# The end of a pipelined kernel: the last m on VectorE, acc_a split around acc_b, and the last store in two

### What is the reference?

```python
x = attn_ref(x, weight).reshape(8192, 192)   # causal 7-tap filter along the sequence, softmaxed taps per head
h = x @ w_in1                                # 192 -> 2048
x = (h * sigmoid(1.702 * h)) @ w_out1        # 2048 -> 192
h = x @ w_in2
Pn = a[0] + a[1]*h + a[2]*h*h + a[3]*h*h*h
Q = 1.0 + abs(b[0])*abs(h) + abs(b[1])*h*h
out = (Pn / (Q + 1e-6)) @ w_out2
```

### What does the change do?

The last duo's m is made by VectorE in two halves of 512 columns each, and GpSimd skips it; the two halves of g follow. TensorE takes the last duo as acc_a unit 0, acc_b units 0 and 1, acc_a unit 1, where it took acc_b and then acc_a. ScalarE copies the last acc_a, where VectorE did. The last half of the rows is stored as columns 0 to 127 and then 128 to 191, each when its copy is done, where one store waited for both copies.

```diff
--- before.py
+++ after.py
@@ -197,7 +197,7 @@
         w1_hi = sem("w1_hi"); w1_lo = sem("w1_lo"); w1_lo_first = sem("w1_lo_first"); w2_hi = sem("w2_hi"); w2_lo = sem("w2_lo")
         d1_nhi = sem("d1_nhi"); d1_nlo = sem("d1_nlo"); d1_hi = sem("d1_hi")
         ident_cleared = sem("ident_cleared"); ident_ready = sem("ident_ready")
-        inverse_root = sem("inverse_root"); y_b_added = sem("y_b_added"); root_ready = sem("root_ready"); abs_ready = sem("abs_ready"); halo_cleared = sem("halo_cleared")
+        last_m = sem("last_m"); inverse_root = sem("inverse_root"); y_b_added = sem("y_b_added"); root_ready = sem("root_ready"); abs_ready = sem("abs_ready"); halo_cleared = sem("halo_cleared")
         setup_dve = sem("setup_dve"); setup_act = sem("setup_act")
         h1_ready = sem("h1_ready"); g1_ready = sem("g1_ready"); g1_used = sem("g1_used"); g1_b_used = sem("g1_b_used")
         g1_nhi_ready = sem("g1_nhi_ready"); g1_low_first = sem("g1_low_first")
@@ -233,9 +233,6 @@
         def negated(v):
 
             return live(v) and v >= TOTAL - DUOS
-
-        def m_of(v):
-            return ab if last(v) else m
 
         def downs2_a(n):
 
@@ -361,9 +358,12 @@
             dst = out_rows[bass.ds((TILES - 1) * NT, NT), :].rearrange("(j p) d -> p j d", p=P)
             sp.wait_ge(y_ready, 4 * TILES - 2)
             sp.dma_start(dst[:, 0::2, :], y_out[:, 0::2, :]).then_inc(y_stored, 16)
+
+            sp.wait_ge(y_last, 1)
+            sp.dma_start(dst[:, 1::2, 0:P], y_out[:, 1::2, 0:P]).then_inc(y_stored, 16)
             sp.wait_ge(y_last, 2)
-            sp.dma_start(dst[:, 1::2, :], y_out[:, 1::2, :]).then_inc(y_stored, 16)
-            sp.wait_ge(y_stored, 16 * (TILES + 1))
+            sp.dma_start(dst[:, 1::2, P:D], y_out[:, 1::2, P:D]).then_inc(y_stored, 16)
+            sp.wait_ge(y_stored, 16 * (TILES + 2))
 
 
         @block.tensor
@@ -403,9 +403,9 @@
                 f, rows = 2 * d + k, slice(l.lo_row, l.lo_row + DB)
                 return mm(banks[:, k, :], up_b_lo[rows, f * P:(f + 1) * P], l.x_b[rows, p, :], start=False, stop=True)
 
-            def down_a(v):
-
-                for k in range(2):
+            def down_a(v, units=range(2)):
+
+                for k in units:
                     f = 2 * (v % DUOS) + k
                     done = mm(L2.acc_a[:], L2.down[:, f, 0:P], L2.g[:, v % 3, k, :], start=f == 0, stop=f == STEPS - 1)
                 return done
@@ -598,9 +598,16 @@
 
                     for _ in range(2):
                         mm(L1.acc_a[:], ident[:], xt_a[:, HALO:], start=True, stop=True)
-                ahead = 1 if n == TOTAL + 1 else 0
-                downs_b(n, downs2_b(n)[ahead:])
-                downs_a(n, downs2_a(n)[ahead:])
+                if n == END:
+
+                    pe.wait_ge(last_g2, 1)
+                    down_a(TOTAL - 1, (0,))
+                    downs_b(n, downs2_b(n))
+                    down_a(TOTAL - 1, (1,)).then_inc(g2_a_used, 1)
+                else:
+                    ahead = 1 if n == TOTAL + 1 else 0
+                    downs_b(n, downs2_b(n)[ahead:])
+                    downs_a(n, downs2_a(n)[ahead:])
                 if n == TOTAL:
 
                     up_alone(n + 1)
@@ -792,6 +799,8 @@
                     act.wait_ge(y_transposed, 2 * (TILES - 1))
                     y_b_half(0, True)
                     y_b_half(1, True)
+                    act.wait_ge(g2_a_used, TOTAL)
+                    fn(y_a[:], L2.acc_a[:], ACT.Copy, scale=-1.0).then_inc(acc2_a_read, 1)
                 if s == S_ACC2 and 0 <= i - 2 < TILES - 2:
                     act.wait_ge(g2_b_used, DUOS * (i - 1))
                     y_b_half(0)
@@ -1009,9 +1018,13 @@
                     dve.wait_ge(z1_ready, v + 1)
                     dve.wait_ge(g2_a_used, v - 2)
                     dve.wait_ge(g2_b_used, v - 2)
-                    dve.wait_ge(m_ready, v + 1)
+                    dve.wait_ge(seed_ready, v + 1)
+                    dve.wait_ge(q_ready, v + 1)
                     for c in range(2):
-                        stt(gv[:, c, :], m_of(v)[:, c, :], 2.0, zv[:, c, :], ALU.subtract, ALU.mult).then_inc(last_g2, 1)
+                        tt(ab[:, c, :], s2[:, c, :], inverse[v % 2][:, c, :], ALU.mult).then_inc(last_m, 1)
+                    for c in range(2):
+                        dve.wait_ge(last_m, c + 1)
+                        stt(gv[:, c, :], ab[:, c, :], 2.0, zv[:, c, :], ALU.subtract, ALU.mult).then_inc(last_g2, 1)
                 elif live(v) and not by_root(v):
                     dve.wait_ge(s1_ready, v + 1)
                     dve.wait_ge(z1_ready, v + 1)
@@ -1048,9 +1061,6 @@
                         rows = slice(half * DB, (half + 1) * DB)
                         stt(y_b[rows, :], acc_b[rows, half * HALF:(half + 1) * HALF], -1.0, y_b[rows, :], ALU.mult, ALU.add)\
                             .then_inc(y_b_added, 1)
-                    dve.wait_ge(g2_a_used, TOTAL)
-                    dve.wait_ge(y_transposed, 2 * (TILES - 1))
-                    ts(y_a[:], L2.acc_a[:], -1.0, None, ALU.mult).then_inc(acc2_a_read, 1)
                 if y_turns(n) == (TILES - 1, 1):
                     dve.wait_ge(y_transposed, 2 * TILES)
                     dve.wait_ge(y_stored, 16 * (TILES - 1))
@@ -1148,21 +1158,20 @@
 
             def step(n):
                 v = n - LAG_RATIO
-                if live(v):
+                if live(v) and not last(v):
                     pool.wait_ge(seed_ready, v + 1)
                     if by_root(v):
-                        pool.wait_ge(q_ready, min(v + 2, TOTAL))
+                        pool.wait_ge(q_ready, v + 2)
                     else:
                         if live(v + 1):
                             pool.wait_ge(h2_read, v + 2)
                         if alone(n):
                             pool.wait_ge(z1_ready, v + 1)
                     if negated(v - 1):
-                        if not last(v):
-                            pool.wait_ge(g2_ready, v)
+                        pool.wait_ge(g2_ready, v)
                     else:
                         wait(pool, s2_ready, v)
-                    tt(m_of(v), sq_of(v), inverse[v % 2] if by_root(v) else seed, ALU.mult).then_inc(m_ready, 1)
+                    tt(m, sq_of(v), inverse[v % 2] if by_root(v) else seed, ALU.mult).then_inc(m_ready, 1)
                 if live(n) and n >= LAG_UP2:
 
                     pool.wait_ge(g1_nhi_ready, n + 1)
```

### Where does the old version spend its time?

One profiled execution on the slowest core, in us unless ns is written; L12 is line 12 of the kernel. 1 busy time (PEld: TensorE's weight loads), 2 busy tenths in 40 slices (PEclk: granted clock), 3 DMA queues, 4 the chain that ended last, 5 costly groups with the idle time before them and its releaser, 6 DMA issues.

```text
span 1277.4 us, 15527 instructions
## 1 busy us (share of the span) xinstructions
PE 1262.2 (99%) x5114; PEld 755.2 (59%) x5114; DVE 1110.6 (87%) x1219; ACT 1086.5 (85%) x1248; POOL 536.0 (42%) x386
## 2 busy tenths in 40 slices
PE   8999999999999999999999999999999999999998
PEld 6656565665665665665565665566565565665543
DVE  6678998979889898998979889798998979887897
ACT  7668888888988888888888988888888888888885
POOL 3324444444444443444444444444444444443432
PEclk9999999999999999999999999999999999999999
DMA  7235455446455455455445455455455455454300
GB/s 196 81 95 120 104 134 129 114 122 141 107 129 128 107 143 121 114 132 128 115 123 138 110 128 128 107 140 124 111 134 129 114 123 127 115 125 112 79 0 25
DMA packets 107789, 148.63 MB, mean 116 GB/s; under 512 B 20921, under 2 KB 45245, under 8 KB 107709
## 3 DMA queue, kind: packets, MB, share of 16 engines
q0 software_dynamic: 34048, 61.89, 28.5%
q1 hardware_dynamic: 73184, 85.75, 19.9%
q10 hardware_dynamic: 477, 0.01, 0.0%
HBM read 13.64 MB, written 6.29 MB: 16 GB/s over the span
## 4 chain that ended last, share of the span: by engine, by line
PE 93%; DVE 3%; issue 1%; DMA 1%; ACT 1%; POOL 0%; ACTq 0%; DVEq 0%; POOLq 0%
PE acc_b L430 17%; PE acc_a L410 17%; PE h L377 9%; PE h L378 9%; PE h L379 9%; PE h L380 9%; PE h L404 7%; PE acc_a L423 6%; PE acc_a L425 5%; PE acc_a L424 4%; PE acc_b L436 1%; DMA g_low<-g_nhi 1%; DVE g L971 1%; PE turned L460 1%; PE turned L443 0%
## 5 line engine op out<-in xcount | busy, mean ns | idle before, releaser
L1165 POOL TENSOR_TENSOR work<-work 128x1024 f32<-128x1024 f32 x124 | 298.1, 2404 | 491.6 <-ACT work L733 400.9
L1171 POOL DMA_DIRECT2D g_low<-g_nhi x236 | 207.9, 1020 | 183.5 <-DMA g_low<-g 177.1
L1001 DVE TENSOR_TENSOR work<-work,h 128x1024 f32<-128x1024 f32 x119 | 145.2, 1220 | 116.8 <-ACT work L733 116.7
L410 PE MATMUL acc_a<-g,down 128*128 128x512 f32 x512 | 238.5, 607 | 1.7 <-ACT y_a L801 1.7
L430 PE MATMUL acc_b<-g,down 128*64 128x512 f32 x480 | 219.3, 599 | 0.0
L430 PE MATMUL acc_b<-g,down_b 128*64 128x512 f32 x480 | 218.8, 599 | 0.0
L692 ACT ACTIVATE work<-h,par 128x1024 f32<-128x1024 f32 x128 | 142.6, 1114 | 88.0 <-PE h L404 87.1
L377 PE MATMUL h<-x_a_hi,up_a_hi 128*128 128x512 f32 x510 | 207.2, 406 | 1.4 <-ACT g L748 0.6
L379 PE MATMUL h<-x_a_hi,up_a_lo 128*128 128x512 f32 x510 | 199.7, 392 | 0.0
L378 PE MATMUL h<-x_a_lo,up_a_hi 128*128 128x512 f32 x510 | 199.6, 391 | 0.0
L380 PE MATMUL h<-x_b,up_b_hi 128*128 128x512 f32 x510 | 199.3, 391 | 0.0
(11 more groups left out here) (158 smaller groups left out, 2001.7 us busy)
## 6 DMA issues: line engine op xcount, KB each, us to landing
g_low<-g SPq DMA_DIRECT2D x236, 256.0 KB, 2.4
g_low<-g_nhi POOLq DMA_DIRECT2D x236, 256.0 KB, 4.2
out<-y_out SPq DMA_DIRECT2D x15, 384.0 KB, 3.0
x_in<-in_x SPq DMA_DIRECT2D x16, 256.0 KB, 3.2
x_in<-in_x SPq DMA_DIRECT2D x32, 64.0 KB, 2.8
work<-in_moe_w_in SPq DMA_DIRECT2D x8, 256.0 KB, 4.4
work<-in_moe_w_in SPq DMA_DIRECT2D x16, 128.0 KB, 4.5
x_b<-x_hb SPq DMA_DIRECT2D x30, 64.0 KB, 2.1
```

The lines of the kernel that those rows point to most:

```text
L410: done = mm(L2.acc_a[:], L2.down[:, f, 0:P], L2.g[:, v % 3, k, :], start=f == 0, stop=f == STEPS - 1)
L1001: tt(tu, tu, h, ALU.mult).then_inc(t2_ready, 1)
L1165: tt(m_of(v), sq_of(v), inverse[v % 2] if by_root(v) else seed, ALU.mult).then_inc(m_ready, 1)
L1171: pool.dma_start(g_low[:, n % 2, k, :], g_nhi[:, n % 2, k, :], accum_op=ALU.add)\
```

### How long did it take before?

| | |
|---|---|
| time, median of three runs | 1277.47 us |
| the profiled execution's own time | 1279.23 us |
| its span in the profile | 1277.4 us |
| TensorE (PE) busy | 1262.2 us, 99% |
| VectorE (DVE) busy | 1110.6 us, 87% |
| ScalarE (ACT) busy | 1086.5 us, 85% |
| GpSimd (POOL) busy | 536.0 us, 42% |

### Faster or slower?

The edit hardly moved the run time (-0.13%).

The changed kernel takes 1276.60 us (median of 22 runs, 1275.40 to 1279.25), the kernel before, in as many runs beside it, 1278.02 (1276.87 to 1280.09). The ratio is 0.9987, with a 95% interval of 0.9981 to 0.9993: faster by 0.13%, some 1.4 us by the medians, 1.7 by the ratio and 1.47 from the fastest run to the fastest.

What follows compares the result with a forecast made beforehand. The last 15 us were taken as bound by a chain of waits through GpSimd's m, VectorE's g and 5.9 us of TensorE. Terms -1.9 + 0.05 + 0.25 = -1.6 us gave 1275.8 us, range 1274.7 to 1277.0.

Steps and rivals of the forecast that it cites:

- the likeliest case: Whole kernel: the time changes by no more than 0.2% either way, chance 0.86.
- g shortens by 2.03 us, and TensorE starts that much earlier: VectorE's g for the duo before the last: 1.22 us instead of 3.25; TensorE starts at 1264.51, 2.03 us earlier.
- VectorE's m makes TensorE wait about 0.1 us: Last duo: first half of g ready at 1267.55, TensorE free at 1267.50, so it waits about 0.1 us.
- TensorE takes 2.92 us for the last duo in the new order, and acc_a ends 1.9 us earlier: Last duo on TensorE: products keep their 2.92 us, acc_a ends near 1270.55, a gain of 1.9 us.
- The order was taken as neutral: TensorE's last duo: the order a, b, b, a was to keep its 2.92 us.
- y_a on ScalarE, y_b on the path: 0 to 0.1 us lost: Copies after the last acc_a: ScalarE's y_a takes 0.58 us against VectorE's 0.69, y_b sets the transposes; 0 to 0.1 lost.
- The third store loses 0.25 us: SyncE's stores at the end: the third goes out about 0.4 us later than the second did; 0.25 us lost.
- The other side: End of kernel: g stays at 3.25 us for another reason, TensorE waits 0.1, third store costs 0.3; time 1277.9 us.
- the copies behind it: After the last acc_a: y_a's and y_b's copies up to the transposes, entered in the sum as +0.05 us.

### Why was the prediction right, and which term was off?

**Main cause.** The gain comes from GpSimd's last m leaving the stretch in which VectorE makes g for the duo before the last. Beside it, that g took 3.25 us; without it, 1.23. With the last m moved to VectorE and nothing else changed, the kernel took 1276.57 us against 1278.22 before, and the tail, from the start of that g to the end, went from 14.17 to 12.89 us; the whole change brings it to 12.68. With the whole change and an unread product of the same size put back on GpSimd, on other tiles, g took 3.25 us again and the time was 1278.16. In both cases with the product, g ended 1.08 us after GpSimd did, and so did another VectorE instruction of the kernel before that lapped over GpSimd's m by 0.29 us only: it waited for GpSimd to end.

**The size.** I forecast 1275.8 us, 1.6 below the 1277.47 of then. The kernel before measured 1278.02 over more runs, and the change 1276.60: 1.4 less, 1.49 in the tail of the profile. The time lies in the forecast range of 1274.7 to 1277.0, and the change is within 0.2%, as the likeliest case had it. Of the 0.8 us by which the time is above the forecast, 0.55 is that the kernel before itself measured more over 22 runs than over three. That the gain came so close, 1.49 against 1.6, is partly luck: one term was 0.28 us too large and another missed by 0.1 to 0.2 the other way.

**g shortens by 2.03 us, and TensorE starts that much earlier.** Right: acc_b of the duo before the last started 1.28 us into the tail instead of 3.31. TensorE's filler products, whose result nothing reads, ended at 1262.05, 0.15 us before it.

**VectorE's m makes TensorE wait about 0.1 us.** Right. The first half of the last g was ready 4.37 us into the tail, forecast 4.32; TensorE stood idle for 0.13 us there.

**TensorE takes 2.92 us for the last duo in the new order, and acc_a ends 1.9 us earlier.** This is the term that was mis-sized. From 1265.33 to 1268.52 TensorE took 3.19 us, and acc_a ended 1.62 us earlier (7.60 against 9.22). About 0.2 of the 0.27 is the new order: before, from the first product of the last duo to the end of its last, TensorE took 3.00 us (1269.46 to 1272.46), and with acc_a's units apart it changes once more between groups of products. The other 0.08 is how I read the 2.92: from the end of the product before, which acc_b's start laps over when TensorE comes to it without a wait, and here it waited.

**The order was taken as neutral.** I counted no gain or loss for it, and before the experiments I even held it to be a loss. It is a gain of 0.4 us once g comes in halves: with acc_b first, as in the changed kernel with the old order, acc_b took 1.68 us instead of 1.03, because its two units no longer ran side by side, and the tail was 13.07 us instead of 12.68. Taking a unit of acc_a first fills the 0.6 us until the second half of g is there. The forecast gave the last duo 2.92 us whatever the order; without the reordering it would have taken 3.60, from the first half of g on (8.00 - 4.40).

**y_a on ScalarE, y_b on the path: 0 to 0.1 us lost.** Slightly off. y_b does set the transposes now, as expected, but they start 0.84 us after acc_a's end instead of 0.94: 0.1 gained, where 0 to 0.1 lost was forecast.

**The third store loses 0.25 us.** Right: 0.24. With a single store for the last half of the rows the tail was 12.44 us. Each issue keeps SyncE busy for about half a microsecond, and the first of the two goes out no sooner than the single store does (9.99 us into the tail), since SyncE is still at the store before it. So it only delays the second, by 0.52 us where 0.4 was forecast, of which 0.28 come back.

**The other side.** I named as the strongest way to a slower kernel that g's 3.25 us had another reason than GpSimd's m, with 1277.9 us. The kernel with the product on GpSimd put back is close to that case, with g at 3.25 us and the rest of the change in place, and took 1278.16, as much as the kernel before beside it (1278.22). The other reason wasn't there: g took 1.23 us without a GpSimd product beside it and 3.25 with one.

**The sum.** In tails: the m on VectorE alone -1.28, TensorE's order -0.39 (12.68 - 13.07), y_a on ScalarE -0.10, the split store +0.24: -1.53 against the measured -1.49, with up to 0.1 us of rounding in each difference. In the forecast's own terms: acc_a's end -1.62 (forecast -1.9), the copies behind it -0.10 (+0.05), the stores +0.24 (+0.25).

### What carries over to other kernels?

Look for an elementwise instruction that takes far more than its usual time in one place (here 3.25 us against 1.23), and for what GpSimd does beside it: 2.02 us of that instruction was waiting for a GpSimd product whose result it didn't need, and doing that product on VectorE itself (1.29 us) was cheaper than having it done beside it. When an operand arrives in halves, feed first the product that has nothing to run side by side with, and leave the paired ones until both halves are there. A last store is better whole than split when its parts become ready closer together than the half microsecond that each issue takes.

### What did the runs show of the hardware?

- VectorE isn't always held up by GpSimd. In the changed kernel its instruction L996, which reads h from PSUM, started at 1259.45 in the middle of GpSimd's m (1258.42 to 1260.79) and took its usual 1.28 us. The g that was held up reads both its operands from SBUF, and so does the instruction of the kernel before that began at 1117.61, 0.29 us before GpSimd's m ended, and took 1.37 us instead of 1.22.
- The same gap in TensorE's work was followed by half the clock in one execution and not in another. Before, TensorE had no product for 2.18 us (1264.36 to 1266.54), and then four of acc_b took 1.08 us at a granted clock of 1.00; with the product on GpSimd it had none for 2.2 us, and four of acc_b took 1.97 us. How often each happens, one profiled execution per kernel can't tell; the changed kernel leaves only 0.15 us of that gap. The mean granted clock of a whole run was 1.000 in 11 of 22 runs of the changed kernel, in 3 of 11 with the product on GpSimd and in 1 of the 33 runs of the kernel before, so clock lost after that gap may be a part of the difference between the medians. Where in a run it was lost is not on record; the 1.49 us of the tails hold without it, as no stretch from 1263.00 to 1272.50 of the kernel before was granted less than 1.00.
- With one store for the last half of the rows the last 3.4 us moved 0.39 MB in 544 packets, with two in 816 packets. The late issue of 0.52 us, less the 0.28 us by which the kernel ends sooner after it, gives the loss of 0.24 us; what the larger number of packets costs by itself no run here shows.
